# Banded attention on TensorE: score products issued two blocks at a time, then the transposes and value products of the two older blocks

### What is the reference?

```python
def _attn_ref(q, k, v, n_global, n_local):
    scale = 1.0 / np.sqrt(D)
    scores = scale * np.matmul(q, k.transpose(0, 1, 3, 2))
    pos = np.arange(S)
    rel = pos[:, None] - pos[None, :]
    is_global = pos[None, :] < int(n_global)
    is_local = (rel >= 0) & (rel < int(n_local))
    keep = is_global | is_local
    dist = np.where(is_global & ~is_local, float(n_local), np.abs(rel).astype(np.float32))
    bias = -slopes[:, None, None] * dist[None, :, :]
    scores = np.where(keep, scores + bias[None, :, :, :], -1000000000.0)
    scores = scores - np.max(scores, axis=-1, keepdims=True)
    a = np.exp(scores)
    a = a / (np.sum(a, axis=-1, keepdims=True) + 1e-09)
    return np.matmul(a, v)
```

### What does the change do?

TensorE's loop goes in steps of two blocks: scores(g) and scores(g + 1) first, then for n = g and g + 1 the transposes of q, k or x of that n, turn_probs(n - 2) and values(n - 3). VectorE's order follows: for an even g the bias of g alone, then `set_probs_t(g - 2)`, the bias of g + 1, `set_probs_t(g - 1)`. `finish_block` stays behind the bias of every third block (for an odd one now behind the second copy). An even block of VectorE waits for its scores by a wait and a small memset of one of eight columns of `waited`.

```diff
--- before.py
+++ after.py
@@ -1060,15 +1060,17 @@
                     hp, s = g // PAIRS, g % PAIRS
                     if s == 0:
                         dve.wait_ge(bias_set, 2 * hp + 2)
-                    if g >= LAG_T:
-                        set_probs_t(g - LAG_T)
-                    else:
+                    if g % 2 == 0 or g < LAG_T:
                         dve.wait_ge(scores_ready, 2 * g + 2)
-                        nc.vector.memset(waited[:, g:g + 1], 0.0)
+                        nc.vector.memset(waited[:, g % 8:g % 8 + 1], 0.0)
                     cols = win_cols(s % QT)
+                    if g % 2 and g >= LAG_T:
+                        set_probs_t(g - 1 - LAG_T)
                     for hh in range(2):
                         bias_unit(2 * s + hh, prob_w[:, g % 3, hh, 0:cols], score_bank(g, hh)[:, 0:cols],
                                   window_bias(hp, hh)[:, dist_col(s % QT):dist_col(s % QT) + cols])
+                    if g % 2 and g >= LAG_T:
+                        set_probs_t(g - LAG_T)
                     if g % CH == 0 and g >= 2 * CH:
                         window_block(g // CH - 2)
                 for g in range(HP * PAIRS - LAG_T, HP * PAIRS):
@@ -1523,26 +1525,37 @@
                 turn_logits(3)
 
             def window_pass():
-                for g in range(HP * PAIRS + LAG_PV):
+                def begin(g):
                     hp, s = g // PAIRS, g % PAIRS
-                    if g < HP * PAIRS:
-                        if s % QT == 0:
-                            pe.wait_ge(qk_t_set, hp * (4 * B) + 4 + s // QT * 4)
-                        if g >= 2:
-                            pe.wait_ge(scores_biased, 2 * g - 2)
-                        scores(g)
-                        for turns, before, h, b in ((TURN_SECOND, 4, hp, 1), (TURN_NEXT, 8, hp + 1, 0)):
-                            if s in turns and h < HP:
-                                pe.wait_ge(qk_t_set, hp * (4 * B) + before + turns[s])
-                                turn_qk(h, b, turns[s])
-                        if hp == HP - 1 and s in EARLY_X:
-                            if EARLY_X[s] == 0:
-                                pe.wait_ge(qk_t_set, HP * (4 * B))
-                            turn_x(EARLY_X[s])
-                    if 0 <= g - LAG_T < HP * PAIRS:
-                        turn_probs(g - LAG_T)
-                    if g >= LAG_PV:
-                        values(g - LAG_PV)
+                    if s % QT == 0:
+                        pe.wait_ge(qk_t_set, hp * (4 * B) + 4 + s // QT * 4)
+                    if g >= 2:
+                        pe.wait_ge(scores_biased, 2 * g - 2)
+                    scores(g)
+
+                def turn_others(g):
+                    hp, s = g // PAIRS, g % PAIRS
+                    for turns, before, h, b in ((TURN_SECOND, 4, hp, 1), (TURN_NEXT, 8, hp + 1, 0)):
+                        if s in turns and h < HP:
+                            pe.wait_ge(qk_t_set, hp * (4 * B) + before + turns[s])
+                            turn_qk(h, b, turns[s])
+                    if hp == HP - 1 and s in EARLY_X:
+                        if EARLY_X[s] == 0:
+                            pe.wait_ge(qk_t_set, HP * (4 * B))
+                        turn_x(EARLY_X[s])
+
+                LAST = HP * PAIRS
+                for g in range(0, LAST + 4, 2):
+                    for n in (g, g + 1):
+                        if n < LAST:
+                            begin(n)
+                    for n in (g, g + 1):
+                        if n < LAST:
+                            turn_others(n)
+                        if 0 <= n - LAG_T < LAST:
+                            turn_probs(n - LAG_T)
+                        if 0 <= n - LAG_PV < LAST:
+                            values(n - LAG_PV)
 
             def dense_pair(hp, last):
                 n0 = hp * UNITS
```

### What did one profiled run look like?

One profiled execution on the slowest core, in us unless ns is written; L12 is line 12 of the kernel. 1 busy time (PEld: TensorE's weight loads), 2 busy tenths in 40 slices (PEclk: granted clock), 3 DMA queues, 4 the chain that ended last, 5 costly groups with the idle time before them and its releaser, 6 DMA issues.

```text
span 534.3 us, 9124 instructions
## 1 busy us (share of the span) xinstructions
PE 510.2 (95%) x2900; PEld 430.4 (81%) x2901; DVE 331.9 (62%) x644; ACT 258.9 (48%) x548; POOL 147.0 (28%) x197
## 2 busy tenths in 40 slices
PE   8699999998599999999999999979999999999997
PEld 7587888885478888888888888859889889988985
DVE  3378777775757156547392984755468459549691
ACT  3475767663026254738273865566362352443410
POOL 7047000712023222222222232303152243323400
PEclk9799999999589999999999999999999999999999
DMA  9967557693018239375665794211002001100101
GB/s 161 265 172 173 118 116 174 202 340 122 1 61 295 99 98 309 127 270 174 219 230 182 253 399 175 80 59 61 0 1 98 20 0 51 66 0 1 61 0 59
DMA packets 71859, 70.72 MB, mean 132 GB/s; under 512 B 51008, under 2 KB 51024, under 8 KB 71824
## 3 DMA queue, kind: packets, MB, share of 16 engines
q1 hardware_dynamic: 66016, 54.80, 34.2%
q0 software_dynamic: 3824, 12.35, 6.5%
q10 hardware_dynamic: 1984, 3.15, 1.8%
HBM read 58.74 MB, written 11.54 MB: 132 GB/s over the span
## 4 chain that ended last, share of the span: by engine, by line
PE 89%; DVE 5%; SPq 2%; DMA 1%; issue 1%; ACT 1%; DVEq 0%; ACTq 0%
PE bank_a L1610 10%; PE bank_a L1612 10%; PE bank_a L1611 10%; PE bank_c L1610 8%; PE bank_c L1612 8%; PE bank_c L1611 8%; PE bank_b L1612 4%; PE bank_b L1611 4%; PE bank_b L1610 4%; PE bank_b L1462 4%; PE bank_c L1476 4%; PE bank_c L1475 3%; PE bank_b L1653 3%; PE bank_t L1452 3%; PE bank_t L1415 2%; PE bank_a L1452 2%
## 5 line engine op out<-in xcount | busy, mean ns | idle before, releaser
L1261 DVE TENSOR_TENSOR w_lo<-mix_w,w_hi 128x1024 fp32r<-128x1024 f32 x64 | 74.7, 1218 | 0.0
L854 ACT ACTIVATE w_hi<-mix_w 128x1024 fp32r<-128x1024 f32 x64 | 64.2, 1057 | 12.9 <-issue 12.9
L774 ACT ACTIVATE region<-region,neg_max 128x256 f32<-128x256 f32 (+1 forms) x96 | 46.3, 483 | 34.9 <-DVE neg_max L1023 34.9
L1610 PE MATMUL bank_c<-w_hi,hid_hi 128*128 128x512 f32 x128 | 52.8, 412 | 0.0
L1610 PE MATMUL bank_a<-w_hi,xe_hi 128*128 128x512 f32 x128 | 51.4, 402 | 0.5 <-DVE xe_lo L1265 0.5
L1047 DVE COPY region<-bank_b 128x512 f32<-128x512 f32 (+1 forms) x48 | 30.9, 644 | 32.3 <-PE bank_b L1462 30.4
L1612 PE MATMUL bank_a<-w_hi,xe_lo 128*128 128x512 f32 x128 | 50.0, 391 | 0.0
L1612 PE MATMUL bank_c<-w_hi,hid_lo 128*128 128x512 f32 x128 | 50.0, 391 | 0.0
L1611 PE MATMUL bank_a<-w_lo,xe_hi 128*128 128x512 f32 x128 | 49.9, 390 | 0.0
L1611 PE MATMUL bank_c<-w_lo,hid_hi 128*128 128x512 f32 x128 | 49.8, 389 | 0.0
L1610 PE MATMUL bank_a<-x_hi,w_hi 128*128 128x384 f32 x128 | 44.4, 347 | 3.1 <-DVE x_lo L1343 3.0
(11 more groups left out here) (296 smaller groups left out, 1216.1 us busy)
## 6 DMA issues: line engine op xcount, KB each, us to landing
mix_w<-in_moe_w SPq DMA_DIRECT2D x64, 512.0 KB, 5.7
region<-in_q SPq DMA_DIRECT2D x16, 192.0 KB, 3.7
region<-in_k SPq DMA_DIRECT2D x16, 192.0 KB, 4.0
region<-in_v SPq DMA_DIRECT2D x16, 192.0 KB, 2.8
x_rows<-x_tok POOLq DMA_DIRECT2D x4, 768.0 KB, 5.4
out<-region SPq DMA_DIRECT2D x12, 256.0 KB, 2.1
region<-y_tokens ACTq DMA_DIRECT2D x9, 256.0 KB, 2.8
mix_w<-in_moe_w_k SPq DMA_DIRECT2D x4, 512.0 KB, 6.6
```

The costliest lines, as they stand in the source:

```text
L774: nc.scalar.activation(src, src, ACT.Exp, bias=neg_max[:, c:c + 1], scale=-1.0, accum_out=row_sum[:, c:c + 1]).then_inc(probs_ready, 1)
L854: nc.scalar.activation(w_hi[s][:, piece(n)], raw[:, piece(n)], ACT.Copy).then_inc(w_hi_split, 1)
L1261: tt(w_lo[s][:, piece(n)], raw[:, piece(n)], w_hi[s][:, piece(n)], ALU.subtract).then_inc(w_split[n], 1)
L1610: mm(out, lhs[0], rhs[0], start=first, stop=False)
```

### How long did it take before?

| what | us |
|---|---|
| time, median of 3 runs | 535.08 |
| the profiled execution's own time | 535.96 |
| its span | 534.3 |
| PE busy | 510.2 (95%) |
| DVE busy | 331.9 (62%) |
| ACT busy | 258.9 (48%) |
| chain that ended last, share of PE | 89% |
| PE busy in 80 to 100 us, of 20 | 20.00 |
| DVE busy in 80 to 100 us, of 20 | 14.21 |
| ACT busy in 80 to 100 us, of 20 | 13.94 |

### What was expected?

TensorE was taken as the limit in the attention blocks, with about 1 us of waits. Fewer switches save 2.4 us, a tighter handshake adds 1.2, net 1.2 us: 533.9 us predicted, range 532.6 to 535.6.

### What happened to the run time?

New time over old: 0.9965, so close to no change.

| | time, us | ratio to the kernel before, 95% interval |
|---|---|---|
| before, median of 20 runs | 535.65 (532.72 to 537.52) | |
| changed, median of 20 runs | 533.68 (531.06 to 537.73) | 0.9965 (0.9951 to 0.998) |

A forecast was written before the change was run, and what follows sets the result against it.

The forecast's parts named there:

- The step that failed: TensorE, attention blocks: the switch from values to scores costs about 0.1 us; every second one goes, 24 x 0.1 = 2.4 us.
- The second term: Attention, tighter handshake: transposes wait for VectorE's copy, 0.3 us each at s = 0 of three pairs of heads, 1.2 in all.
- VectorE's side: At s = 0: VectorE gets scores at about 0.54 us, ends bias at 1.0, finish_block at 1.95, copy at 2.65.
- the gain reaches the end: Stages behind follow the end of attention through the routing, so the net 1.2 us should reach the kernel's end.

### Why was the prediction right, and where its terms were off?

The forecast was a gain of 1.2 us to 533.9 us, with most weight on faster by over 0.2%; 533.68 us was measured, a ratio of 0.9965 (0.9951 to 0.998), a gain of 1.9 us. It was right in direction and near in size, but two of its terms were much too small and a third was missing. The joined score products bring about 7.5 us, later copies into the one bank take back about 3.6, and about 2 are lost elsewhere, most of it, as far as the runs show, to a VectorE operation that waits for GpSimd. That these nearly cancelled to the forecast is luck. That the time itself was met within 0.2 us is luck once more: the forecast started from 535.08 us, the median of 3 runs, and 20 runs gave 535.65.

**The main cause of the gain.** TensorE issues without a gap in the attention blocks but for about 1 us, so only the matmuls' order could save time. It saves because each run of score products pays at its ends. These run on 64 of the 128 rows, two heads at once, and everything around them on all 128. Joined, a pair of score blocks with 256 keys takes 1.06 us where it took 1.27. With one run fewer between values and scores (0.1 us), and transposes that start sooner behind values than behind scores (0.33 against 0.39 us for three), a pair of blocks saves 0.34 us. The scores of the first two of the 24 pairs stand ahead of the wait for q and k and bring nothing; the other 22 bring about 7.5 us. With the same loop and the two score products moved apart by a transpose (and a small wait more on VectorE), a pair of blocks went from 3.77 back to 4.16 us (4.11 before the change) and the kernel took 538.7 us, 2.3 more than the kernel before on that chip. That it is the number of rows that counts, and not another difference of the score products, no run isolates.

The Trainium skill says of this, in "TensorEngine Tiling (Array Packing)", section Key Properties, that "changing tiling mode (not just tile) drains the TensorE". The traces agree as far as they go: about 0.1 us more for the step ahead of each change between 64 and 128 rows, in either direction.

**The step that failed: "the switch from values to scores costs about 0.1 us. Every second one goes away: 2.4 us".** The 0.1 us is right for the values; that a like price lies inside the score products, at both ends of their run, was not read. The 0.31 us of each score step were taken for its plain cost. The kernel before had the comparison: at the very start, with nothing yet to transpose, it issues two blocks' scores side by side, and there a step of the same shape takes 0.22 us (11.63 to 11.85):

```profile
11.63 0.38 PE L1452 MATMUL bank_t<-region 64*128 64x256 f32 x1
...
11.85 0.38 PE L1452 MATMUL bank_t<-region 64*128 64x256 f32 x1
```

The term was about 7.5 us, not 2.4.

**The second term: 0.3 us at s = 0 of three pairs of heads, 1.2 us in all with the other tight places.** The mechanism was right: one PSUM bank for transposed probabilities, so the second transposes wait for VectorE's copy, with the normalisation of three blocks (0.9 us) ahead of it. VectorE's side was right too: the copy ends 2.69 us after the scores began (64.83 to 67.52), forecast at 2.65. But TensorE was ready at 2.2 us and not at 2.4, since the joined scores take 0.86 us there and not 1.05 and the values 0.84, and the transposes start only 0.14 us behind the copy's end (67.66). So at s = 0 the wait costs about 0.65 us, at s = 6, 7 about 0.2 us, though transposes of k lie between, and at s = 10, 11 about 0.2. Three times the first and four times each of the others are about 3.6 us. With the normalisation put behind the copy, a pair of heads took 23.95 us in place of 24.60, so that wait is real; this order costs about 2.1 of the 3.6 us.

**The missing term.** These two leave 3.9 us, and the attention stage does end 3.9 us earlier when nothing disturbs it. A part of the rest was lost to VectorE's addition of 1e-9 to the row sums, an operation of 0.17 us that took up to 2.2 us while GpSimd worked. With filler transposes that hold up the clock before the blocks, the change gave 2.0 us (533.42 and 531.38); with the addition left out of both kernels as well, it gave 3.5 us (533.04 and 529.53). So about 1.5 us hang on the addition. That size is uncertain, with 6 to 12 runs of each and the two comparisons on different chips; by the ratios the change gave 2.5 and 4.0 us. The kernel before did not gain by leaving it out (0.9955 and 0.9968 of the unedited one), so there the delays mostly fell into slack. They did not always: an addition of 2.18 us made one of its pairs of blocks 1.0 us longer. In the new order the bank passes on more: TensorE waited 1.2 us behind an addition of 1.80 and 1.5 us behind one of 2.16, and after the second the clock fell as well, in an execution that took 5 us longer than the others of its kernel (536.45 against 530.86 to 531.55).

**The clock in the idle time was not it, as far as the medians show.** The profiles suggested that the changed kernel lost more to the granted clock (0.50 until 25.3 us against 21.4). Filler transposes in the idle time kept it at 1.00 there in both, and the distance stayed at 2.0 us. The lower clock costs the kernel before 3.0 us (536.43 to 533.42; 2.4 by the ratio), and the changed one about as much (its ratio went from 0.9965 to 0.9908, the two on different chips).

The forecast that the gain reaches the end holds but for some 0.4 us (3.9 at the end of attention, 3.5 at the end by the medians, 4.0 by the ratios); whether these went anywhere, and where, stays open.

### What carries over to other kernels?

Where products on part of TensorE's rows alternate with full ones, compare the start-to-start step of the same shape in the middle and at the ends of its run; the difference is what each run fewer can bring, here 0.2 us in the scores and 0.34 with their neighbours. Then look at what the grouping takes away between two users of a single buffer: put no other work ahead of the copy that frees it (about 2.1 us here), and expect more of every late VectorE operation to reach TensorE from then on. A change of 0.4% should be compared with the same disturbances taken out of both kernels, since a profile of each can differ more by chance.

### What did the runs show of the hardware that was not expected?

A tiny VectorE operation can wait for GpSimd. The addition on 128x6 elements, from SBUF to SBUF, took 1.80 us beside a GpSimd subtraction of 2.36 us and ended 0.02 us after it; in the kernel before 2.18 us beside one of 2.35 (it ended at 43.91, the subtraction at 43.89). A GpSimd cast holds it up too: 0.53 us in the kernel before, ended at 95.16, the cast at 95.14. In the six profiles with the addition, 21 additions began during a GpSimd cast or subtraction in the attention stage; 20 ended 0.02 to 0.04 us after it, and the other began 0.1 us before its end and took its usual 0.16. A reciprocal of the same 128x6 elements in its place was never held up: with the addition left out, 17 reciprocals began beside such work in two profiles and took 0.18 or 0.19 us each. The Trainium skill, "SBUF — State Buffer", section "SBUF: two separate sides", calls the port pair that VectorE and GpSimd share an exclusive lock, held for a whole instruction, and lists VectorE's two-port modes among those that need it; the long additions agree with it. That the addition runs in such a mode and the reciprocal doesn't, no run here shows.

With filler and without the addition the kernel before stayed within 1.65 us over 12 runs (532.63 to 534.28), while the 17 of the unedited kernel on the same chip spread over 6.7 us (531.17 to 537.91). So the two edits together took most of the spread away. They didn't make it faster than its luckiest runs, of which the fastest was 531.17 us.

The granted clock also fell to 0.50 in the middle of dense work: in the changed kernel with filler it fell after a wait of 1.5 us for a late copy, and stayed there for about 10 us. With the score products set apart it fell after waits of 1.42 and 1.48 us (0.51 in 31 to 32 us, 0.50 in 51.5 to 52.5). After waits of 1.0 us (with filler) and 1.2 us (the changed kernel as it is) it stayed at 1.00. The row of the first of these stretches:

```profile
102.00:112.00 10.00, 10.00 (x49) 0.51 0.96 353
```

49 matmul records in 10 us, where this kernel has 82 in 10 us on average between 30 and 60 us (245 in 30 us).
